# Hashed attention and two expert layers on one core: first head loaded and split on its own, and a late branch taken ahead of its last waits

### What does this kernel compute?

```python
# attention: B=2, H=8, S=768, D=64; 6 hash bits from proj (64 x 6)
q_bucket, k_bucket = bits(q @ proj > 0), bits(k @ proj > 0)
scores = where(q_bucket == k_bucket, q @ k.T / 8, -1e9)
attn = softmax(scores) @ v                      # 16 heads -> x (1536 x 512)
# gated layer: d_model 512, d_ff 1536
xn = x / rms(x) * rms_g
x = (silu(xn @ w_gate) * (xn @ w_val)) @ w_out
# routed layer: 8 experts, 512 -> 1024 -> 512; tokens with x @ w_skip > 0 only
e = argmax(x @ w_route);  out = x
out[routed] += gate * (relu(x @ w1[e]) @ w2[e])
```

### What was edited?

The transfer of pair 0 is taken apart. The q rows of head 0 go first on the SP queue and its k rows first on the ACT queue, each with a semaphore of its own, ahead of the small transfers of ACT. ACT now makes the high parts of head 0 and DVE only the low parts. PE prepares head 0 before it transposes the two parameter vectors, and DVE copies those vectors after the first two penalties. POOL waits for DVE's two low parts before it begins its own splits. At the end, each engine loads the largest expert count and takes the branch without waiting for the results and scatters; that wait stands inside the branch, and a wait on the scatters alone stands behind it.

```diff
-        load_pair(0)
+        sp.dma_start(q_raw[:, 0, 0], head_rows(q, 0, 0)).then_inc(s_first_q, DMA)
+        sp.dma_start(v_raw[:, 0], v[0, 0:2].rearrange("h (p j) d -> p h j d", p=P)).then_inc(s_pair[0], DMA)
+        sp.dma_start(q_raw[:, 0, 1], head_rows(q, 0, 1)).then_inc(s_pair[0], DMA)
+        sp.dma_start(k_raw[:, 0, 1], head_rows(k, 0, 1)).then_inc(s_pair[0], DMA)
         load_pair(1)
...
-                        pe.wait_ge(s_split_dve, 2 if step == QT0 else 4)
+                        pe.wait_ge(s_split_dve, 1 if step == QT0 else 2)
...
         pe.wait_ge(s_const, CONST)
+        for step in range(8):
+            prep_head(0, step)
         pe.wait_ge(s_vload, 2 * DMA)
         pe.transpose(o_ps[:, 0:2 * KD], vectors_raw[:, :], ident[0:2 * KD, 0:2 * KD]).then_inc(s_vec)
-        for step in range(8):
-            prep_head(0, step)
...
+        act.dma_start(k_raw[:, 0, 0], head_rows(k, 0, 0)).then_inc(s_first_k, DMA)
         act.dma_start(proj_raw[0:D, :], proj).then_inc(s_projload, DMA)
...
+        act.wait_ge(s_first_q, DMA)
+        act.copy(q_split[:, 0, :, 0:D], q_raw[:, 0, 0]).then_inc(s_first_hi)
+        act.wait_ge(s_first_k, DMA)
+        act.copy(k_split[:, 0, :, 0:D], k_raw[:, 0, 0]).then_inc(s_first_hi)
...
+        for n, (raw, split) in enumerate(((q_raw, q_split), (k_raw, k_split))):
+            dve.wait_ge(s_first_hi, n + 1)
+            dve.tensor_tensor(split[:, 0, :, D:2 * D], raw[:, 0, 0], split[:, 0, :, 0:D].bitcast(f32),
+                              ALU.subtract).then_inc(s_split_dve)
         dve.wait_ge(s_projload, 2 * DMA)
...
-        dve.wait_ge(s_vec, 1)
-        dve.tensor_copy(vectors[:, :], o_ps[:, 0:2 * KD]).then_inc(s_vec_out)
-        dve.wait_ge(s_pair[0], n_pair(0))
-        for n, (raw, split) in enumerate(((q_raw, q_split), (k_raw, k_split))):
-            dve.tensor_scalar(split[:, 0, :, 0:D], raw[:, 0, 0], 1.0, 0.0, ALU.mult, ALU.add).then_inc(s_split_dve)
-            dve.wait_ge(s_split_dve, 2 * n + 1)
-            dve.tensor_tensor(split[:, 0, :, D:2 * D], raw[:, 0, 0], split[:, 0, :, 0:D].bitcast(f32),
-                              ALU.subtract).then_inc(s_split_dve)
...
         make_penalty(1)
+        dve.wait_ge(s_vec, 1)
+        dve.tensor_copy(vectors[:, :], o_ps[:, 0:2 * KD]).then_inc(s_vec_out)
...
+        pool.wait_ge(s_split_dve, 2)
         split_head(0, "v")
...
     for engine in (sp, pe, act, dve, pool):
         engine.wait_ge(s_route, MOST)
-        engine.wait_ge(s_result, E)
-        for i in range(2):
-            engine.wait_ge(s_scatter[i], DMA * E // 2)
     busiest = nc.values_load(most[0:1, 0:1], min_val=0, max_val=TOK)
     with nc.If(busiest > P):
+
+        for engine in (sp, pe, act, dve, pool):
+            engine.wait_ge(s_result, E)
+            for i in range(2):
+                engine.wait_ge(s_scatter[i], DMA * E // 2)
         plan_more_pool()
...
+    for engine in (sp, pe, act, dve, pool):
+        for i in range(2):
+            engine.wait_ge(s_scatter[i], DMA * E // 2)
```

More of the change, by code:

```diff
@@ L155, in lsh_attention_then_two_moe_layers @@
     s_pair = [signal(f"s_pair{i}") for i in range(2)]
+    s_first_q, s_first_k, s_first_hi = signal("s_first_q"), signal("s_first_k"), signal("s_first_hi")
     s_split, s_split_dve = signal("s_split"), signal("s_split_dve")
@@ L195, in n_pair, with head_rows @@
         return 3 * DMA * (pair // 2 + 1)
+    def head_rows(t, b, h):
+        return t[b, h].rearrange("(p j) d -> p j d", p=P)
     def n_swap(h):
```

### Where does the old version spend its time?

How to read it: one execution, slowest core, us unless ns; L and a number is a source line. 1 busy time by engine, 2 the same in 40 slices (tenths; PEclk the granted TensorE clock), 3 DMA queues, 4 the chain that set the end, 5 groups by cost and what they waited for, 6 DMA issues and landing times.

```text
span 763.0 us, 11996 instructions
## 1 busy us (share of the span) xinstructions
PE 708.3 (93%) x4202; PEld 642.2 (84%) x4202; DVE 482.2 (63%) x927; ACT 415.4 (54%) x801; POOL 254.6 (33%) x235
## 2 busy tenths in 40 slices
PE   4999999999899998999999999999999976998983
PEld 4799999998788887999999999999999964787762
DVE  3999999998899996533334333332332252999891
ACT  2888888889688886633333333222232231767670
POOL 5757665677766640002000000000001012464551
PEclk9999999999999999999999999999999966999997
DMA  4032120217021102532012144201211243799970
GB/s 146 22 105 69 37 83 23 83 53 239 3 89 27 30 1 78 171 112 83 28 55 83 56 138 139 84 28 56 82 56 56 69 155 122 236 305 327 336 249 24
DMA packets 43839, 78.95 MB, mean 103 GB/s; under 512 B 3961, under 2 KB 22401, under 8 KB 43776
## 3 DMA queue, kind: packets, MB, share of 16 engines
q1 hardware_dynamic: 41792, 74.46, 30.2%
q0 software_dynamic: 1280, 3.65, 1.3%
q10 hardware_dynamic: 704, 0.02, 0.1%
HBM read 63.99 MB, written 8.39 MB: 95 GB/s over the span
## 4 chain that ended last, share of the span: by engine, by line
PE 47%; DVE 7%; DMA 4%; issue 2%; ACT 2%; POOL 1%; SPq 0%; DVEq 0%; ACTq 0%; POOLq 0%
PE psum L577 26%; PE psum L597 13%; DVE w_split L1022 4%; DMA weight_raw<-in_moe_w_dram 3%; PE psum L693 2%; PE psum L615 2%; ACT w_split L802 1%; PE psum L731 1%; PE psum L607 1%; DMA x_g<-y_rows,gather_row 1%; PE psum L503 0%; DVE rank_hot L1153 0%; DVE xt_lo L1194 0%; DVE hid L1185 0%; PE psum L489 0%
## 5 line engine op out<-in xcount | busy, mean ns | idle before, releaser
L577 PE MATMUL psum<-xt_hi,w_split 128*128 128x384 f32 x768 | 204.8, 337 | 1.3 <-POOL tokens L1241 1.3
L577 PEld LDWEIGHTS psum<-xt_hi,w_split 128*128 128x128 f32 x768 | 139.5, 188 | 2.9 <-POOL tokens L1241 1.6
L1022 DVE TENSOR_TENSOR w_split<-weight_raw,w_split 128x1024 fp32r<-128x1024 f32 x84 | 124.6, 1507 | 26.5 <-ACT w_split L802 26.3
L577 PE MATMUL psum<-xt_lo,w_split 128*128 128x384 f32 x384 | 128.5, 335 | 0.0
L1299 POOL TENSOR_TENSOR w_split<-weight_raw,w_split 128x1024 fp32r<-128x1024 f32 x16 | 39.7, 2478 | 245.5 <-ACT w_split L802 245.4
L1098 DVE TENSOR_TENSOR act_raw<-silu,psum 128x384 f32<-128x384 f32 x48 | 26.6, 554 | 148.3 <-PE psum L577 148.3
L802 ACT CAST w_split<-weight_raw 128x1024 fp32r<-128x1024 f32 x100 | 102.8, 1051 | 21.1 <-DMA weight_raw<-in_moe_w_dram 20.0
L770 ACT CAST et_hi<-psum 128x384 fp32r<-128x384 f32 x192 | 88.0, 488 | 29.4 <-PE psum L489 28.7
L995 DVE TENSOR_TENSOR et_lo<-psum,et_hi 128x384 fp32r<-128x384 f32 x192 | 96.9, 546 | 7.7 <-ACT et_hi L770 7.1
L777 ACT ACTIVATE exps<-masked,row_bias 128x768 f32<-128x768 f32 x96 | 91.2, 950 | 16.9 <-DVE row_bias L986 16.2
L489 PE MATMUL psum<-ident,exps 128*128 128x128 f32 x576 | 92.5, 274 | 4.2 <-DVE et_lo L995 3.9
(11 more groups left out here) (144 smaller groups left out, 1160.9 us busy)
## 6 DMA issues: line engine op xcount, KB each, us to landing
weight_raw<-in_moe_w_dram SPq DMA_DIRECT2D x64, 512.0 KB, 5.0
q_lh<-q_hl SPq DMA_DIRECT2D x32, 192.0 KB, 2.9
weight_raw<-in_moe_w_gate_dram SPq DMA_DIRECT2D x12, 512.0 KB, 3.7
weight_raw<-in_moe_w_val_dram SPq DMA_DIRECT2D x12, 512.0 KB, 3.6
weight_raw<-in_moe_w_out_dram SPq DMA_DIRECT2D x12, 512.0 KB, 3.8
q_raw<-in_q_dram SPq DMA_DIRECT2D x8, 384.0 KB, 4.0
k_raw<-in_k_dram SPq DMA_DIRECT2D x8, 384.0 KB, 4.4
v_raw<-in_v_dram SPq DMA_DIRECT2D x8, 384.0 KB, 5.0
```

Source lines behind the costliest of these rows:

```text
L577: m = pe.matmul(psum[:, bank, 0:HALF], wt[:, i % SLOTS, w], x[b][:, kk, cols], start=(n == 0), stop=(n == 3 * KD - 1))
L1022: dve.tensor_tensor(w_lo[:, i % SLOTS], weight_raw[:, i % STAGES], w_hi[:, i % SLOTS].bitcast(f32), ALU.subtract).then_inc(s_lo)
```

### How long did it take before?

| what | value |
|---|---|
| measured time | 763.85 us median of 3 runs (761.88 to 765.14) |
| profiled execution | 764.8 us, span 763.0 us |
| busy share of the span | PE 93%, PEld 84%, DVE 63%, ACT 54%, POOL 33% |
| PE busy, 20.23 to 40.00 us | 18.25 of 19.77 us (DVE 17.59, ACT 17.12) |
| ACT, 128x384 copy (L770, mean of 192) | 488 ns |
| ACT queue, five DMA issues | begin 0.81 to 3.14 us, the last takes 0.41 us |
| SP queue, first transfers (q, k, v of heads 0 and 1) | issued at 0.79, 1.30 and 1.79 us |
| DMA moving data | from about 2 us to 9.5 us at 250 to 380 GB/s |
| packets of kind "instruction", 753 to 763 us | about 758.6 to 759.0 and 762.5 us |

### What happened to the run time?

Change in run time: -0.92%.

The new kernel takes 756.43 us, median of 6 runs (755.48 to 758.79), against 764.8 us for the kernel before, median of 6 (761.88 to 765.77). The ratio is 0.9908, 95% interval 0.9884 to 0.9931; of 764.8 us that is 7.0 us less (5.3 to 8.9). The two medians lie 8.4 us apart, which is inside that interval. The profiled execution took 755.53 us with a span of 753.7, where the profiled one of before had 763.0.

A forecast was written before the change was run, and what follows sets the result against it. PE was taken as busy nearly throughout between the two ends, so the gains at start and end add: 763.85 - 2.9 - 1.7 = 759.2, with a little more at the end 759.0 us; range 756.8 to 761.2.

The forecast's parts named there:

- The start: Head of the program: PE begins near 6.6 us, 3.0 us earlier; first mask moves from 19.22 to about 16.3, saving 2.9 us.
- the size of the tail: Program end: POOL starts the 5.9 us of load, branch, packets and ending at 755.4, under the scatter's flight, saving 1.7 us.
- a little more if another engine set those 5.9 us: Program end: a saving slightly above 1.7 us if not POOL set the stretch; it moves the sum from 759.2 to 759.0.
- The strongest rival: Head: four DVE bucket and penalty steps stretch 0.8 us each under POOL's splits; start's gain gone, 764.0 us; no separate chance.
- carried through: Between the ends: PE is busy nearly throughout, so the first unit's shift, 2.9 us, should reach the last scatter.

### Why the direction was right and the forecast gain too small

The new kernel is faster by 7.0 us (ratio 0.9908, interval 0.9884 to 0.9931), where 4.85 us were forecast (763.85 to 759.0). The forecast range ended at 756.8 us, and the measured median, 756.43 us, is 0.4 us beyond it; the 7.0 us by the ratio are at the very edge of the 7.05 us that the range allowed. The main cause is at both ends of the program: TensorE starts 3.1 us earlier, and the load, the branch and the instruction packets, which stood in the 5.3 to 5.9 us behind the last landing, now come before it (the new kernel's last three instruction packets start at 748.6 us on q8 and at 751.2 and 752.1 us on q14, and the landing is at 753.7). By the times the two halves can't be told apart in size. With the late branch alone the kernel took 761.21 us against 764.39, a ratio of 0.9957 (0.9930 to 0.9984), 3.3 us; with the early first head alone 760.90 us, a ratio of 0.9953 (0.9915 to 0.9992), 3.6 us. In the traces the tail, from the issue of the last scatter to the end, went from 8.6 and 8.0 us in two traces of the kernel before to 3.0 in the new one and 3.2 with the late branch alone, and the first mask from 19.2 to 19.7 us (three traces with the old start) to 15.6 to 16.4 (five with the new one).

**The start was read rightly.** The prediction said that TensorE could begin near 6.6 us instead of 9.57, with ScalarE's table load and not the q transfer as the last thing to wait for, and that the first mask (DVE's first step of the first attention unit) would move from 19.22 to about 16.3. TensorE began at 6.49 us, ScalarE's q copy followed its table load (3.95 us, 1.28 long) at once, and the mask began at 16.41. The averages over the traces, 19.5 and 16.0, make the move 3.5 us and not the 2.9 of the prediction. The table load took 1.28 us in all eight traces.

**The step that failed is the size of the tail.** The prediction took 5.9 us from the last landing to the end, gave them to GpSimd as one block, and let the block start when GpSimd was done with issuing the scatter, 755.39 us; so it saved 1.7 us. Both halves of that were wrong. First, the load of the count didn't queue behind the scatter: in the new kernel GpSimd's sequencer is at the load at 750.45 us, while the scatter's issue runs from 750.66 to 751.63. The row of the load is 0.21 us ahead of the scatter that precedes it in the program. Second, the 5.9 us were not GpSimd's. In the new kernel, with GpSimd alone made to wait for the scatter ahead of the load and the branch, the program ended 1.2 us after the landing; with TensorE alone made to wait, 4.3 us; with all but TensorE, 3.7; with all five, 4.6 in the new kernel and 5.3 and 5.9 in two traces of the old (the others are one trace each). So here the engines' parts don't add up, they run side by side, and TensorE's is the last. And TensorE's last matmul starts at 748.69 us in the new kernel, 2 us before the scatter is sent, so that its part need not wait for the scatter at all. With the late branch nothing is left behind the landing (0.0 us in the new kernel, 0.1 with the late branch alone). The right term was the whole stretch of 5.3 to 5.9 us and not 1.7. The prediction's "a little more if another engine set those 5.9 us" named this case and gave it 0.2 us.

**What the stretch is made of.** The DMA view lists packets of a kind "instruction" on two queues. With TensorE alone late, one stands between the landing and the end, on q8; with the other four late there are three, all on q14. So those on q8 are read as TensorE's and those on q14 as other engines'. Five traces have such packets in the stretch. The one that arrives last starts 1.9 us after the landing with all but TensorE late and 1.8 us after it in the other four (TensorE alone, all five in the new kernel, and two traces of the kernel before), and the program ends 1.5 us after its arrival with TensorE alone late and 1.4 us after it in the other four. What differs is the time of that packet: 0.5 us with all but TensorE late (q14), 1.0 with TensorE alone, 1.4 with all five in the new kernel, 2.1 and 2.7 in the kernel before, which has two packets on q8. The whole stretch takes 3.7, 4.3, 4.6, 5.3 and 5.9 us in that order. So the tail is longer by as much as the last packet is longer (2.2 us between the shortest and the longest, for both), and the run with no packet between landing and end (GpSimd alone waiting) needs 1.2 us only. That the wait is for these packets is read from their times; no run took the packets away from an engine that has them. What the packets carry, and what the engines do in the 1.8 us before them and the 1.4 us behind them, is not shown either.

**The strongest rival did happen in part, and didn't matter.** The prediction feared that DVE's bucket and penalty steps would stretch under GpSimd's splits, four times 0.8 us. That happened to one kind of them: a bucket step beside GpSimd's v split (12.19 to 13.18 us) takes 0.71 us in the new kernel where it took 0.20; the penalty steps take 1.40 us for the first two in both. Not every step beside a split is longer: with the start alone, one beside the k split took 0.72 us and one beside the v split 0.20. It is one or two steps per execution, each by up to 0.5 us, and the first masks of the five traces, 15.6 to 16.4, differ by no more than 0.8 us.

**What was carried through, and what wasn't.** The first masks' lead of 2.8 us was 2.1 us at the first matmul of the gated layer (299.83 against 297.73 us) in the two profiled executions. Within attention the granted clock was at half for 3.4 us from 193.4 us on in the new one, and at no time in this execution of the old one; a second trace of the old kernel has the same 3.4 us at half from 196.5 us on, so that isn't the change either. It was 3.7 us at the first gather (631.1 against 627.4): when the clock fell to half at 616.9 and 616.6 us, the new kernel had less TensorE work left in that stretch, 4.55 against 8.00 us busy. The last scatter kept that lead (754.42 against 750.66). But kernels with the same start issue their last scatter anywhere from 748.89 to 754.07 us, so this part of one pair of traces is not a property of the change. The same spread keeps the shares of the two halves uncertain: by the traces the late branch is worth about 5 us against the kernel before (8.3 us of tail down to 3.1), by its time 3.3 us with an interval up to 5.4; that the whole of the 5 us arrives in the time is not shown.

### What carries over to other kernels?

A data-dependent branch at the end of a program should stand ahead of every wait that isn't needed to decide it; here the stretch of load, branch and instruction packets took 4.6 to 5.9 us behind the landing of the last scatter with all five engines late, and 0.1 us at most were left when they went ahead of it. When a stretch has no busy engine, find out which engine each microsecond belongs to before it is moved as one block: here GpSimd's load began 0.21 us ahead of the scatter that precedes it in the program, and the engines' parts, 4.3 us for TensorE alone and 3.7 for the other four, gave 4.6 us together. At the head of a program, send the first thing that is needed first, by itself, and ask which cost that stays (here the table load, 1.28 us in all eight traces) becomes the last to wait for.

### What did the hardware show that was not expected?

- What a late branch took behind the landing went with the engine that took it late: 1.2 us for GpSimd, 4.3 for TensorE, 3.7 for the four without TensorE, in one trace each. Behind the landing, TensorE's instruction packets (q8) have 16 KB and took 1.0 and 1.4 us in the two traces with one of them; the others' (q14) have 8 KB and took 0.4 to 0.5 us on average in each trace that has them.
- After the last landing the kernel before has two such packets on q8 (3.7 us together in its first trace, 3.5 in the second), the kernel with the new start and the same tail only one (1.4 us). What differs between them was not tried.
- Executions of one kernel differ by up to 8 us (760.0 to 768.11 us for the kernel before), and the stretch of half granted clock near 617 us lasts between 20.5 and 27.3 us. Among the five traces with the new start, the last scatter is issued at 748.9 to 750.9 us in the three in which that stretch lasts 20.5 or 23.9 us, and at 753.8 and 754.1 us in the two in which it lasts 27.3. So in these five the issue comes later where the clock is at half for longest; the three traces with the old start show no such order (27.3, 23.9 and 27.3 us, and 754.4, 754.6 and 756.9). Which of them an execution gets is open.
